# A small DFT stage as three products of rounded halves in place of one full-precision product

**Trace summary.** One profiled execution on the slowest core, in us unless ns is written; L12 is line 12 of the kernel. 1 busy time (PEld: TensorE's weight loads), 2 busy tenths in 40 slices (PEclk: granted clock), 3 DMA queues, 4 the chain that ended last, 5 costly groups with the idle time before them and its releaser, 6 DMA issues.

```text
span 880.7 us, 11289 instructions
## 1 busy us (share of the span) xinstructions
PE 868.3 (99%) x3912; PEld 705.4 (80%) x3912; DVE 435.5 (49%) x660; ACT 435.4 (49%) x474; POOL 558.9 (63%) x321
## 2 busy tenths in 40 slices
PE   6999999999999999999999999999999999999998
PEld 6578878778888887878888887877888888888886
DVE  5375544444554554445545544544545545445452
ACT  2474454454454455445455455455454455445443
POOL 1169878744657996955555997874556556555553
PEclk9999999999999999999999999999999999999999
DMA  9751130030014112021005212003000101000001
GB/s 270 209 144 45 37 93 1 16 104 25 1 55 124 36 34 77 1 60 60 25 0 138 60 36 89 4 0 120 25 1 33 52 0 46 1 1 23 25 1 48
DMA packets 27411, 46.66 MB, mean 53 GB/s; under 512 B 4901, under 2 KB 15881, under 8 KB 27365
## 3 DMA queue, kind: packets, MB, share of 16 engines
q1 hardware_dynamic: 27365, 46.01, 17.8%
HBM read 27.34 MB, written 18.66 MB: 52 GB/s over the span
## 4 chain that ended last, share of the span: by engine, by line
PE 96%; DVE 1%; issue 1%; DMA 0%; ACT 0%; DVEq 0%; ACTq 0%
PE acc L483 20%; PE acc L489 20%; PE acc L485 20%; PE ring L452 10%; PE ring L453 10%; PE ring L454 10%; PE ring L414 2%; PE ring L447 2%; PE acc L503 1%; PE ring L429 1%; PE ring L430 1%; DMA xin<-x_dev 0%; PE ring L529 0%; DVE wo_lo L691 0%; DVE base L706 0%
## 5 line engine op out<-in xcount | busy, mean ns | idle before, releaser
L358 POOL TENSOR_TENSOR g_lo<-g,g_hi 128x1024 fp32r<-128x1024 f32 (+1 forms) x192 | 454.4, 2367 | 285.4 <-ACT g_hi L608 285.4
L606 ACT ACTIVATE g<-h 128x1024 f32<-128x1024 f32 (+1 forms) x192 | 200.4, 1044 | 397.1 <-DVE h L711 396.9
L706 DVE SCALAR_TENSOR_TENSOR base<-u_mid,e_mid,ring 128x512 f32<-128x512 f32 (+1 forms) x192 | 141.3, 736 | 334.7 <-PE ring L454 331.8
L483 PE MATMUL acc<-g_hi,wo_hi 128*128 128x512 f32 (+1 forms) x768 | 301.6, 393 | 0.0
L485 PE MATMUL acc<-g_hi,wo_lo 128*128 128x512 f32 (+1 forms) x768 | 299.3, 390 | 0.0
L489 PE MATMUL acc<-g_lo,wo_hi 128*128 128x512 f32 (+1 forms) x768 | 299.2, 390 | 0.0
L608 ACT ACTIVATE g_hi<-h 128x1024 fp32r<-128x1024 f32 (+1 forms) x192 | 197.1, 1027 | 0.0
L489 PEld LDWEIGHTS acc<-g_lo,wo_hi 128*128 128x128 f32 x768 | 144.7, 188 | 32.4
L485 PEld LDWEIGHTS acc<-g_hi,wo_lo 128*128 128x128 f32 x768 | 144.7, 188 | 30.3
L483 PEld LDWEIGHTS acc<-g_hi,wo_hi 128*128 128x128 f32 x768 | 144.5, 188 | 30.5
L710 DVE TENSOR_TENSOR h<-base,ring 128x512 f32<-128x512 f32 (+1 forms) x192 | 130.1, 678 | 19.4
(11 more groups left out here) (50 smaller groups left out, 472.0 us busy)
## 6 DMA issues: line engine op xcount, KB each, us to landing
xin<-x_dev SPq DMA_DIRECT2D x28, 384.0 KB, 4.9
out_t<-out_sb SPq DMA_DIRECT2D x32, 256.0 KB, 2.3
a_in<-a_scr SPq DMA_DIRECT2D x48, 128.0 KB, 2.4
a_scr<-a_out SPq DMA_DIRECT2D x12, 384.0 KB, 3.0
out_t<-out_sb SPq DMA_DIRECT2D x16, 241.0 KB, 3.4
win<-w_in SPq DMA_DIRECT2D x4, 512.0 KB, 6.2
wout<-w_out SPq DMA_DIRECT2D x2, 1024.0 KB, 7.5
u_mid<-mid_rows SPq DMA_DIRECT2D x8, 256.0 KB, 3.9
```

What stands on the lines that cost most here:

```text
L358: nc.gpsimd.tensor_tensor(g_lo[r % LAG][:, :, 0:WIDTH[j]], g[:, r % 2, :, 0:WIDTH[j]], g_hi[r % LAG][:, :, 0:WIDTH[j]].bitcast(f32), ALU.s ...
L483: nc.tensor.matmul(acc[:, a, 0:WIDTH[j]], wo_hi[:, f, w], g_hi[r % LAG][:, s, 0:WIDTH[j]], start=f == 0, stop=False)
L606: nc.scalar.activation(g[:, r % 2, :, 0:WIDTH[j]], h[:, r % 2, :, 0:WIDTH[j]], ACT.Silu)
L706: nc.vector.scalar_tensor_tensor(base[:, r % 2, w], u_mid[j][:, :], e_mid[:, f:f + 1], ring[:, half, 0, w], ALU.mult, ALU.add).then_inc(ba ...
```

**Starting point.**

- time, median of 3 runs: 882.03 us (881.65 to 882.26)
- profiled execution, its time / its span: 882.52 / 880.7 us
- busy share PE, PEld, DVE, ACT, POOL: 99%, 80%, 49%, 49%, 63%
- granted TensorE clock, mean: 0.999
- longest waits of PE that the trace lists: 6.7 us once at the start, 0.8, 0.5, 0.3 us once each

**Reference program.**

```python
def _attn_ref(x):                       # x: 4 x 3008 x 256
    X = np.fft.fft(x, axis=1)
    X = np.fft.fft(X, axis=2)
    return X.real.astype(np.float32)

def _moe_ref(x, w_in, w_out):           # 12032 tokens, 256 -> 2048 -> 256
    h = x @ w_in
    g = h * (1.0 / (1.0 + np.exp(-h)))
    return (g @ w_out).astype(np.float32)
```

**Patch.** The table `dft47` is rounded by ScalarE and its remainder taken by VectorE, once, at the start. The folded input of batches 1 to 3 now goes to a small buffer `xc` of two slots; ScalarE rounds a slot of it to `x_hi` (`round_x`) and GpSimd takes the remainder `x_lo` (`rest_x`), both in the round after the corner step, so that a slot takes four units in place of three. Each full-precision matmul of a `dft47` job becomes a `split_product`, and the job waits for `x_lo_ready`. The two halves of the slots share one buffer. The `dft47` jobs move from units 18, 19, 30, 31 to 19, 20, 35, 36, and the "even" and "odd" jobs of tiles 2 and 3 from 20, 21, 38, 39 to 22, 23, 41, 42. Batch 0 keeps its full-precision first stage.

```diff
@@ -54,10 +54,12 @@
...
-SUM_AFTER = {4 + 3 * c: c for c in range(SLOTS)}
+SUM_AFTER = {3 + 4 * c: c for c in range(SLOTS)}
 EVEN_ODD_AFTER = {r + 1: c for r, c in SUM_AFTER.items()}
 CORNER_AFTER = {r + 2: c for r, c in SUM_AFTER.items()}
-DFT47_AFTER = [18, 19, 30, 31]
+ROUND_AFTER = {r + 3: c for r, c in SUM_AFTER.items()}
+REST_AFTER = {r + 3: c for r, c in SUM_AFTER.items()}
+DFT47_AFTER = [19, 20, 35, 36]
 
 
 def schedule(last):
@@ -66,9 +68,9 @@
...
-    after = {4: ("even", 1), 5: ("odd", 1), 20: ("even", 2), 21: ("odd", 2)}
+    after = {4: ("even", 1), 5: ("odd", 1), 22: ("even", 2), 23: ("odd", 2)}
     if not last:
-        after.update({38: ("even", 3), 39: ("odd", 3)})
+        after.update({41: ("even", 3), 42: ("odd", 3)})
         after.update({r: ("dft47", c) for c, r in enumerate(DFT47_AFTER)})
     jobs = []
     for r in range(LAG, UNITS if last else UNITS + LAG):
@@ -104,6 +106,7 @@
 
 
         dft47 = sb("dft47", [ROWS0, 6, ROWS1])
+        dft47_hi, dft47_lo = sb("dft47_hi", [ROWS0, 4, ROWS1], f32r), sb("dft47_lo", [ROWS0, 4, ROWS1], f32r)
         dft64 = sb("dft64", [P, 2, P])
         e_hi, e_lo = sb("e_hi", [P, FF], f32r), sb("e_lo", [P, FF], f32r)
         o_hi, o_lo = sb("o_hi", [P, FF], f32r), sb("o_lo", [P, FF], f32r)
@@ -113,6 +116,7 @@
         xin = sb("xin", [ROWS0, XBUF, 4, 2, P])
         xs = sb("xs", [ROWS0, 2, 4, P])
         xeo = sb("xeo", [ROWS0, 2, 2, 2, P])
+        xc = sb("xc", [ROWS0, 2, 4, P])
         with ExitStack() as early:
             fold = sb("fold", [P, 2, 2, P], stack=early)
             um = sb("um", [BATCH, COLS], stack=early)
@@ -120,7 +124,8 @@
             xm_eo = sb("xm_eo", [ROWS1, 2, BATCH, HALF], stack=early)
             mid47 = sb("mid47", [ROWS1, 2, 2, K1 // 2], stack=early)
             am = sb("am", [P, BATCH, K1 // 2], stack=early)
-        xc = [sb(f"xc{part}", [ROWS0, 4, SLOTS // 2, P]) for part in range(2)]
+        x_hi = sb("x_hi", [ROWS0, 4, SLOTS // 2, P], f32r)
+        x_lo = sb("x_lo", [ROWS0, 4, SLOTS // 2, P], f32r)
         a_out = sb("a_out", [ROWS1, 2, SLOTS // 2, 2, P])
         a_in = sb("a_in", [P, PAIRS, 2, P])
 
@@ -160,6 +165,8 @@
         x_loaded = [sem(f"x_loaded{i}") for i in range(XBUF)]
         x_zeroed = sem("x_zeroed")
         xs_ready, xeo_ready, xc_ready = sem("xs_ready"), sem("xeo_ready"), sem("xc_ready")
+        dft47_hi_ready, dft47_lo_ready = sem("dft47_hi_ready"), sem("dft47_lo_ready")
+        x_hi_ready, x_lo_ready = sem("x_hi_ready"), sem("x_lo_ready")
         a_stored = [sem(f"a_stored{i}") for i in range(2)]
         a_loaded = sem("a_loaded")
         filled = sem("filled")
@@ -365,9 +372,15 @@
                 n = rows(c)
                 pool.wait_ge(xeo_ready, b * SLOTS + c + 1)
                 lo, hi = xeo[0:n, c % 2, :, 0, :], xeo[0:n, c % 2, :, 1, :]
-                dst = xc[c // (SLOTS // 2)][0:n, :, c % (SLOTS // 2), :]
-                nc.gpsimd.tensor_tensor(dst[:, 0:2], lo, hi, ALU.add)
-                nc.gpsimd.tensor_tensor(dst[:, 2:4], lo, hi, ALU.subtract).then_inc(xc_ready, 1)
+                nc.gpsimd.tensor_tensor(xc[0:n, c % 2, 0:2], lo, hi, ALU.add)
+                nc.gpsimd.tensor_tensor(xc[0:n, c % 2, 2:4], lo, hi, ALU.subtract).then_inc(xc_ready, 1)
+
+            def rest_x(b, c):
+                n = rows(c)
+                pool.wait_ge(x_hi_ready, (b - 1) * SLOTS + c + 1)
+                at = c % (SLOTS // 2)
+                nc.gpsimd.tensor_tensor(x_lo[0:n, :, at, :], xc[0:n, c % 2], x_hi[0:n, :, at, :].bitcast(f32),
+                                        ALU.subtract).then_inc(x_lo_ready, 1)
 
             nc.gpsimd.memset(xin[ROWS1:ROWS0, 1:XBUF], 0.0).then_inc(x_zeroed, 1)
             pool.wait_ge(xm_loaded, 16)
@@ -393,6 +406,8 @@
                             even_odd_x(pool, nc.gpsimd, b + 1, EVEN_ODD_AFTER[arg])
                         if jobs is JOBS and arg in CORNER_AFTER:
                             corner_x(b + 1, CORNER_AFTER[arg])
+                        if jobs is JOBS and arg in REST_AFTER:
+                            rest_x(b + 1, REST_AFTER[arg])
 
 
             pool.wait_ge(filled, SLOTS)
@@ -408,12 +423,12 @@
                 part, kind = q // 2, q % 2
                 n = rows(part * SLOTS // 2)
                 pe.wait_ge(freed[half], used)
-                pe.wait_ge(xc_ready, (b - 1) * SLOTS + part * (SLOTS // 2) + SLOTS // 2)
+                pe.wait_ge(x_lo_ready, (b - 1) * SLOTS + part * (SLOTS // 2) + SLOTS // 2)
                 for s in range(2):
                     at = kind * 2 + s
-                    last = nc.tensor.matmul(ring[0:ROWS1, half, s, :], dft47[0:n, at],
-                                            xc[part][0:n, at].rearrange("p i d -> p (i d)"),
-                                            start=True, stop=True)
+                    last = split_product(ring[0:ROWS1, half, s, :], dft47_hi[0:n, at], dft47_lo[0:n, at],
+                                         x_hi[0:n, at].rearrange("p i d -> p (i d)"),
+                                         x_lo[0:n, at].rearrange("p i d -> p (i d)"))
                 last.then_inc(filled, 1)
 
             def dft47_first(c, half, used):
@@ -556,6 +571,7 @@
                 layer1(0, r, half, used, ring_slot(UV_SLOT + 1))
                 if r < 2:
                     transform_weights(0, [2 + r])
+            pe.wait_ge(dft47_lo_ready, 1)
 
             def batch(b, jobs):
                 for kind, arg in jobs:
@@ -633,12 +649,23 @@
                                                 ring[0:BATCH, half, bank, 0:WIDTH[j]], ACT.Copy)
                 last.then_inc(freed[half], 1)
 
+            def round_x(b, c):
+                n = rows(c)
+                act.wait_ge(xc_ready, (b - 1) * SLOTS + c + 1)
+
+                if c >= SLOTS // 2:
+                    act.wait_ge(filled, job_slot(JOBS, ("dft47", 1), b - 1)[3])
+                nc.scalar.activation(x_hi[0:n, :, c % (SLOTS // 2), :], xc[0:n, c % 2],
+                                     ACT.Copy).then_inc(x_hi_ready, 1)
+
+
             act.nop().then_inc(g_hi_ready, SEED)
             act.nop().then_inc(acc_read_act, 2)
             for a in range(2):
                 act.nop().then_inc(out_stored[a], 16)
 
             act.wait_ge(dft47_loaded, 16)
+            nc.scalar.activation(dft47_hi[:, :, :], dft47[:, 0:4, :], ACT.Copy).then_inc(dft47_hi_ready, 1)
             nc.scalar.activation(am[0:ROWS1, 0, 0:1], dft47[0:ROWS1, 0, 0:1], ACT.Silu)
             for c in range(SLOTS):
                 half, _, _, fill = ring_slot(c)
@@ -674,6 +701,8 @@
                         if arg % FB == LAG - 1 and arg > FB:
                             copy_acc(b, arg // FB - 1)
                         silu(b, arg, half, read)
+                        if arg in ROUND_AFTER and jobs is JOBS:
+                            round_x(b + 1, ROUND_AFTER[arg])
                     elif kind == "dft47":
                         copy_a(b + 1, arg, half, fill)
                     else:
@@ -739,6 +768,8 @@
                 if c >= 2:
                     dve.wait_ge(filled, ring_slot(c - 2)[3])
                 even_odd_x(dve, nc.vector, 0, c)
+            dve.wait_ge(dft47_hi_ready, 1)
+            rest(dft47_lo[:, :, :], dft47[:, 0:4, :], dft47_hi[:, :, :]).then_inc(dft47_lo_ready, 1)
             for q in range(4):
                 split_eo(o_lo, o_hi, q, q + 1)
             for q in range(2):
```

**Estimate beforehand.** The prediction took TensorE, busy 99% of the span, to set the pace. From 882.0 us it took off 3.8 for cheaper products and added 8.7 for waits: 886.9 us, slower, range 884.0 to 889.5.

**Outcome.** New time over old: 1.0048, so close to no change.

The changed kernel takes 886.45 us (median of 5 runs, 886.27 to 887.14); the kernel before, beside it, 882.03 us (881.65 to 882.62). The ratio is 1.0048 with an interval of 1.0036 to 1.0059: slower by 4.4 us. The profiled execution took 886.34 us, its span is 884.5 us.

A forecast was written before the change was run, and what follows sets the result against it.

The forecast's parts named there:

- The saving: On TensorE, each of 12 dft47 jobs takes 1.40 us instead of 1.71, 0.31 us less, 3.8 us in all.
- The waits: TensorE waits about 1.45 us for the remainder behind units 19 and 35, in each of three turns, about 8.7 us.
- What was said to cost nothing: GpSimd's rounds stay about as full with four-unit slots, ScalarE has time for rounding, the dft47 split falls into idle time.
- The rounding: On ScalarE, one rounding takes about half of a 1.04 us activation, in time that ScalarE has.
- The way to the other side: On GpSimd, the remainders land before TensorE asks, leaving only the saving, 878.2 us; chance of faster 0.08.

**Why the prediction was right.**

The main cause of the slowdown, by runs: the change made TensorE, which sets the pace (98 to 99% busy), wait six times, twice in each loop turn, for the last remainder (`x_lo`) of a half of the slots (0 to 3, 4 to 7). These waits cost 8.5 us, and the cheaper products gave back 4.1 us. The runs make a table of two by two (us):

| | full-precision products | three products of rounded halves |
|---|---|---|
| no wait for the remainder | 882.43 (before); 882.34 (its folds and jobs in the new places) | 878.33 (jobs one unit later); 878.68 (remainder ahead of the split of g) |
| wait for the remainder | 890.91 | 886.45 (the change; before beside it 882.03) |

The two effects add: +8.5 - 4.1 = +4.4 us, as measured. The 95% intervals leave each of the two open by about 1.5 us, so that they add up to the tenth is chance; the count from the trace, 8.5 us lost and 4.0 us saved, agrees with them.

- The saving. The prediction took 1.71 us for a job in full precision and 1.40 us for six matmuls of rounded halves, 3.8 us over 12 jobs. The trace shows 1.38 us, 4.0 us over 12 jobs; with the waits removed by moving the jobs one unit on, the kernel was 4.1 us faster than before. That 1.71 us is the right count, and not the 1.31 us from the start of its row (330.98) to the start of the next matmul's (332.29), is decided by this run and by the one with the waits and the full-precision products (890.91 us). The Trainium skill, FP8 and Floating Point Precision, TensorE Precision Notes, says that true FP32 takes four passes through the array. An estimate from that figure, four passes against three of the same length, is a ratio of 4/3. The ratio measured here, 1.71 / 1.38 = 1.24, is lower: by the same count of passes, again an estimate, a pass of the full-precision job takes 1.71 / 8 = 0.21 us, while a product of rounded halves takes 1.38 / 6 = 0.23. Why it takes longer is not shown.

- The waits. The prediction followed one round: the split of `g` in round 18 ends, then comes a remainder as long as a sum of 1.30 us, while TensorE needs 4.21 us for unit 19. That gave a wait of about 1.45 us (its own times, 330.68 and 329.27, differ by 1.41), twice a turn, 8.7 us in all. The trace shows 1.42 us at the first job of a turn and 1.24 us at the third, with 0.08 and 0.09 us more in the first matmul behind each, 8.5 us over three turns; the remainder took 1.27 us there. The pattern was told right. That the size came out only 0.2 us high, and the whole time within 0.5 us (886.9 against 886.45), is in part luck: the six waits themselves were 0.7 us shorter than forecast (8.0 us by pitch), mostly at the third jobs, and the slow first matmul behind each, which the prediction did not have, cost 0.5 us. Why the wait of the third job is shorter was not tried.

- Why only the first and third job. Both stand one unit behind the round that finishes the last slot of their half; the second and the fourth, another unit later, find all done. With the jobs moved by one unit the remainder was ready 2.8 us ahead of the job looked at, and no wait for a remainder was left.

- Why the remainder was late. Not because GpSimd was full: it was busy for 67% of the span, and for 75% of the stretch from 115 to 620 us that holds all six waits, and in the round that decides it even stood idle for 0.23 us ahead of the split of `g`. But there the split (2.42 us), which TensorE needs only three units later, stood ahead of the remainder, which TensorE needs at once. With the two swapped, at unchanged places of the jobs, the kernel took 878.68 us. GpSimd's rate adds to the delay, by the lengths of its rows: its sum of 512 elements a partition takes 1294 ns at the median, VectorE's 682 ns. This is the view of the instructions on the tile `xs` in the kernel before (min/median/max in ns):

```profile
L340 POOL TENSOR_TENSOR xs<-xin x24: 1272/1294/1307, 62.9 to 573.6; 120x512 f32<-120x512 f32 x12, 96x512 f32<-96x512 f32 x12
...
L340 DVE TENSOR_TENSOR xs<-xin x8: 676/682/693, 5.1 to 19.2; 120x512 f32<-120x512 f32 x4, 96x512 f32<-96x512 f32 x4
```

The Trainium skill, GPSIMD Engine Reference, section 3 (Performance versus the Vector engine), has GpSimd 1.96 times slower than VectorE on a `tensor_tensor` add of 2048 elements; the rows here give 1294 / 682 = 1.9 at 512. That VectorE would have taken the remainder in time was not tried.

- What was said to cost nothing. Four units a slot instead of three, the moved jobs, the rounding on ScalarE and the split of the table at the start: the kernel before with its folds and jobs in the new places, and nothing else changed, took 882.34 us against 882.43, and the two kernels with everything but the waits are faster than before by 3.8 and 4.1 us, about the saving. None of these parts shows a cost. The rounding took 0.62 us where half of 1.04 us was forecast, which did no harm: it was done at 328.24, and GpSimd came to the remainder only at 330.16.

- The way to the other side, that the remainders land in time and 878.2 us are left, did not happen here; but it gave the time of the kernels in which they do (878.33 and 878.68 us).

**What to carry to other kernels.**

When one engine is 99% busy, a cheaper operation on it is worth its saving only if the operands that it newly needs are ready when it comes to it: lay the last producer's end against the moment at which the busy engine will ask, taken from the pitch of its work ahead. A producer's share of busy time does not tell this; its order in the one round that decides does. If the margin is negative, move the consumer a step later or put the urgent step ahead of one that is needed later; either is a change of one or two lines, and here each turned 4.4 us of loss into about 4 us of gain.

**What was not expected of the hardware.**

The first matmul behind each of the six waits of 1.2 to 1.4 us held TensorE for 0.30 to 0.32 us (331.49 to 331.80 at one of them) where its neighbours took 0.23, so each wait cost about 0.08 us more than its length. With full-precision products behind the same waits, the job was longer by the same 0.08 us (1.40 against 1.31 us from start to start). What the time goes to is not shown. The waits did not lower the granted clock: the mean was 1.0 of full speed in the changed kernel and 0.999 in the one before.
